# Reordering the tensor engine's work inside an attention chunk: Y1 after the state update, both next grams at the end, x ahead of V

### Which function is being tuned?

```python
def _attn_ref(q, k, v, beta):          # q, k, v: (4, 8, 768, 48)
    k_n = k / (np.linalg.norm(k, axis=-1, keepdims=True) + 1e-06)
    state = np.zeros((B, H, D, D))
    for t in range(S):
        kt, vt, bt = (k_n[:, :, t], v[:, :, t], beta[:, :, t, None])
        y[:, :, t] = np.einsum('bhd,bhde->bhe', q[:, :, t], state)
        v_old = np.einsum('bhde,bhd->bhe', state, kt)
        state = state + bt[:, :, :, None] * np.einsum('bhd,bhe->bhde', kt, vt - v_old)
    return y
# then: x = _moe_ref(y ...); return _moe2_ref(x ...)
```

### Which lines change?

In a chunk TensorE now runs x before V, then S, `turn`, U (its first half after the first of the two copies R), `logit` and the second `turn`, D, and only then Y1 and Y2; then the first gram half, z, `logit` and the second gram half. One gram half that stood between S and `turn` is gone from there. ScalarE puts the copy of x into P ahead of the copies R, lets St wait for Y1, and moves `diagonal(c + 4)` from the middle of chunk c to its end, behind the copies Zs and first block. VectorE gets other shares of inversion work between its gram evictions, and evicts both halves of a chunk's gram near each other. GpSimd's masks and the loads of kq follow the new order.

```diff
-SHARE = (7.5, 3.0, 6.4)
+SHARE = (12.0, 3.5, 1.0)
...
         def _(act):
...
             for c in range(NC):
+                x_out(c)
                 act.wait_ge(s_rf, c + 1)
                 for p in range(2):
                     nc.scalar.copy(R[:, :, p], pieces(pY[:, p, 0:DM])).then_inc(s_r, 1)
-                x_out(c)
                 if c:
                     turn(2 * c - 2)
-                if c and c + 4 < NC:
-                    diagonal(c + 4)
-                if c:
-                    logits_out(2 * c - 2)
                 for p in range(2):
                     act.wait_ge(s_uf, 2 * c + p + 1)
                     nc.scalar.copy(U[:, :, p], pieces(pB[:, p, 0:DM])).then_inc(s_u, 1)
+                if c:
+                    logits_out(2 * c - 2)
+                if c:
+                    turn(2 * c - 1)
                 if c in NORM_AT:
                     squares(NORM_AT[c])
-                if c:
-                    turn(2 * c - 1)
                 act.wait_ge(s_df, c + 1)
+                act.wait_ge(s_y1, c + 1)
...
                     logits_out(2 * c - 1)
-                else:
-                    diagonal(4)
+                if c + 4 < NC:
+                    diagonal(c + 4)
...
             work = steps(1)
-            advance(work, 3.5)
-            gram_out(4, 0, True)
             advance(work, SHARE[0])
             gram_out(4, 1, True)
             sums(3)
-            advance(work, 2.0)
-            gram_out(5, 0)
+            gram_out(5, 0, True)
+            gram_out(5, 1, True)
             scales(3)
-            advance(work, 2.0)
             for c in range(1, NC):
-                if c + 4 < NC:
-                    gram_out(c + 4, 1, True)
                 if c % 2:
                     advance(work, 1000.0)
...
                 advance(work, SHARE[2])
+                if c + 5 < NC:
+                    gram_out(c + 5, 1, True)
...
         def _(pe):
...
             for c in range(NC):
+                if c:
+                    x_part(c)
                 pe.wait_ge(s_vs, c + 1)
...
                 ins.then_inc(s_v, 1)
                 if c:
-                    x_part(c)
                     pe.wait_ge(s_se, 2 * c)
...
                 ins.then_inc(s_rf, 1)
-                if c == 0:
-                    gram(8)
-                elif c + 4 < NC:
-                    gram(2 * c + 9)
                 if c:
                     turn(2 * c - 2)
-
-                pe.wait_ge(s_r, 2 * c + 2)
-                ... (Y1: 64 matmuls, then_inc(s_y1))
-                if c:
-                    logit(2 * c - 2)
 
                 pe.wait_ge(s_p, c + 1)
                 pe.wait_ge(s_q, min(2 * c + 10, 2 * NC) if c else 9)
                 for p in range(2):
+                    pe.wait_ge(s_r, 2 * c + p + 1)
...
                     ins.then_inc(s_uf, 1)
                 if c:
+                    logit(2 * c - 2)
                     turn(2 * c - 1)
...
                 ins.then_inc(s_df, 1)
+
+                ... (Y1: 64 matmuls, then_inc(s_y1))
...
                     gram(2 * c + 10)
                 if c + 1 < NC:
                     z_part(c + 1)
-                if c:
+                if c == 0:
+                    gram(10)
+                else:
                     logit(2 * c - 1)
-                else:
-                    gram(10)
+                if c + 5 < NC:
+                    gram(2 * c + 11)
```

More of the change, by code:

```diff
@@ L219, in _ @@
                     if c + KRING < NC:
-                        if part:
-                            sp.wait_ge(s_uf, 2 * c + 2)
-                        else:
+                        if not part:
                             sp.wait_ge(s_y1, c + 1)
@@ L292, in _ @@
                     mask(c, a)
+            for a in range(2):
+                mask(4, a)
             values(1)
             keys(1)
-            for a in range(2):
-                mask(4, a)
-            for c in range(NC):
-                if c + 4 < NC:
-                    window()
-                    if c + 5 < NC:
-                        mask(c + 5, 0)
+            window()
+            mask(5, 0)
+            window()
+            mask(5, 1)
+            window()
+            mask(6, 0)
+            for c in range(1, NC):
                 if c % 2:
-                    for i, op in enumerate((values, keys)):
+                    for op in (values, keys):
                         if c // 2 + 1 < NC // 2:
@@ L313, in _ @@
                     mask(c + 5, 1)
-                if c % 2 == 0 and c:
+                if c % 2 == 0:
                     if c in NORM_AT:
@@ L317, in _ @@
                     keys(c + 1)
+                if c + 5 < NC:
+                    window()
+                    if c + 6 < NC:
+                        mask(c + 6, 0)
         @block.scalar
@@ L544, in _ @@
                     gram_out(c, a)
+            gram_out(4, 0)
             work = steps(1)
-            advance(work, 3.5)
-            gram_out(4, 0, True)
             advance(work, SHARE[0])
@@ L632, in _ @@
             x_part(0)
+            gram(8)
             pe.wait_ge(s_wr, 16)
@@ L693, in _ @@
                 ins.then_inc(s_df, 1)
+                for u in order:
+                    for e in range(2):
+                        ins = nc.tensor.matmul(pY[half(e), parity(u), place(u)], kq[half(e), sk, u, C:2 * C],
+                                               own(St, half(e), u), start=(u in (0, 4)), stop=False,
+                                               skip_group_check=True)
+                ins.then_inc(s_y1, 1)
                 pe.wait_ge(s_y1, c + 1)
```

### What does the profiler show before the change?

The page is one execution under the profiler, slowest core; times in us unless marked ns, Lnnn a source line. Parts: engine busy times, 40 slices in busy tenths (PEclk is TensorE's granted clock), DMA queues, the critical chain, the costliest instruction groups (busy, mean ns, idle before and its releaser), DMA issues. The chain is left out here.

```text
span 958.0 us, 22786 instructions
## 1 busy us (share of the span) xinstructions
PE 837.5 (87%) x9716; PEld 742.9 (78%) x9716; DVE 471.4 (49%) x864; ACT 354.3 (37%) x620; POOL 130.0 (14%) x148
## 2 busy tenths in 40 slices
PE   3187789889981599999859999999999999999998
PEld 3066677778771499999848888888888888888887
DVE  5989878887107365666535542323223223223222
ACT  3044444553541256455454632322322142242111
POOL 4032131330200323434400000000000000000000
PEclk9599878995995699999959999999999999999999
DMA  8525343422118546666530002002002001001001
GB/s 294 205 85 173 114 146 113 130 92 71 61 60 340 204 173 233 207 223 233 188 99 1 1 1 66 1 1 67 1 1 66 0 0 33 0 0 31 3 1 34
DMA packets 28865, 89.80 MB, mean 94 GB/s; under 512 B 4176, under 2 KB 16592, under 8 KB 26096
## 3 DMA queue, kind: packets, MB, share of 16 engines
q1 hardware_dynamic: 26032, 80.73, 24.9%
q0 software_dynamic: 2432, 7.47, 2.4%
q10 hardware_dynamic: 320, 0.39, 0.1%
HBM read 71.29 MB, written 17.30 MB: 92 GB/s over the span
## 5 line engine op out<-in xcount | busy, mean ns | idle before, releaser
L1433 PE MATMUL pg<-xT,wg 128*128 128x512 f32 x648 | 165.0, 398 | 1.7 <-DVE xT L1361 1.7
L1415 PE MATMUL po<-wo,hh 128*128 128x384 f32 x864 | 163.7, 337 | 0.1
L1371 DVE TENSOR_TENSOR hf<-pv,sil 128x512 f32<-128x512 f32 x72 | 49.8, 692 | 227.9 <-PE pv L1433 200.9
L1433 PE MATMUL pv<-xT,wv 128*128 128x512 f32 x648 | 159.6, 391 | 0.0
L1415 PEld LDWEIGHTS po<-wo,hh 128*128 128x128 f32 x864 | 153.1, 188 | 5.6 <-DVE hh L1373 0.4
L1433 PEld LDWEIGHTS pv<-xT,wv 128*128 128x128 f32 x648 | 122.5, 189 | 26.4
L1433 PEld LDWEIGHTS pg<-xT,wg 128*128 128x128 f32 x648 | 121.1, 190 | 26.4 <-DVE xT L1361 3.0
L1316 ACT CAST hh<-hf 128x512 fp32r<-128x512 f32 x72 | 44.7, 621 | 152.3 <-DVE hf L1371 152.3
L1312 ACT ACTIVATE sil<-pg 128x512 f32<-128x512 f32 x72 | 43.2, 600 | 151.3 <-PE pg L1433 151.2
L1373 DVE TENSOR_TENSOR hh<-hf,hh 128x512 fp32r<-128x512 f32 x72 | 49.9, 693 | 49.5 <-ACT hh L1316 49.5
L1151 PE MATMUL ph<-xh,w1h 128*128 128x256 f32 x576 | 71.9, 287 | 2.1 <-DVE xh L1100 2.1
(11 more groups left out here) (187 smaller groups left out, 1015.6 us busy)
## 6 DMA issues: line engine op xcount, KB each, us to landing
w1s<-in_w SPq DMA_DIRECT2D x9, 1536.0 KB, 6.9
w2s<-in_w SPq DMA_DIRECT2D x9, 1536.0 KB, 6.2
kq<-in_kq SPq DMA_DIRECT2D x24, 512.0 KB, 4.2
kn<-in_ktok SPq DMA_DIRECT2D x12, 384.0 KB, 5.6
vt<-in_vtok SPq DMA_DIRECT2D x12, 384.0 KB, 3.7
ktok<-in_ktok SPq DMA_DIRECT2D x12, 384.0 KB, 4.1
x_gather<-xs SPq DMA_DIRECT2D x24, 192.0 KB, 2.4
x_next<-xs SPq DMA_DIRECT2D x24, 192.0 KB, 2.6
```

The source lines that it names most:

```text
L1371: v.tensor_tensor(hf[:], pv[f % 2][:], sil[:], ALU.mult).then_inc(s_hf, 1)
L1415: ins = nc.tensor.matmul(po[j][:, 0:DM], a[:, j * 128:(j + 1) * 128], w[:, f, :], start=(f == 0 and n == 0), stop=(f == K2 - 1 and n == 2))
L1433: ins = nc.tensor.matmul(ps[:], a[:, k, c], x[:, k, :], start=(k == 0 and n == 0), stop=(k == KD - 1 and n == 2))
```

### What were the times without the change?

| what | value |
|---|---|
| median of 3 runs | 959.81 us (959.42 to 967.41) |
| the profiled execution's own time | 959.74 us |
| its span | 958.0 us |
| PE, DVE, ACT, POOL busy | 837.5, 471.4, 354.3, 130.0 us |
| mean granted TensorE clock | 0.921 |
| first copy R of chunks 0 to 11 | 61.02, 79.77, 102.19, 125.29, 148.78, 167.07, 186.77, 204.69, 224.54, 245.10, 258.94, 276.11 us |
| PE busy and granted clock, 184 to 201 us | 15.79 of 17.00 us, 0.90 |
| PE busy and granted clock, 218 to 235 us | 16.85 of 17.00 us, 0.50 |
| DVE busy, 95 to 112 and 218 to 235 us | 15.26 and 15.52 of 17.00 us |
| DVE busy, 252 to 278 us | 0.00 us |

### What was predicted before the run?

Attention, loaded nearly equally by TensorE's list and VectorE's inversions, was to take three pairs of 120 to 126 us (120.5 before), a fourth of 31 to 37 (37.9), 1 us less in last chunks: about 3 us less, 957 us, range 946 to 970.

### Did it help?

New time over old: 1.0423, so slower.

The changed kernel takes 996.84 us (median of 4 runs, 993.01 to 1000.74), the kernel before, run beside it, 959.62 us: 37 us more, a ratio of 1.0423 (95% interval 1.037 to 1.0475). The profiled execution took 999.46 us with a span of 997.7 us.

A forecast was written before the change was run, and what follows sets the result against it.

The forecast's parts named there:

- U would no longer stand behind gram evictions: Attention stage, TensorE: U no longer stands behind Y1 and a gram whose eviction it waits for; even service would give 34 us pairs.
- VectorE would stand for the diagonal copy and TensorE behind it: Chunks 1, 3 and 5: diagonal copy ends about 4 us after z, delaying inversion and gram eviction; TensorE idles 8 us.
- two dense chunks of 15.5 to 16 us and this wait make a pair of 40 us, 41 or 42 with a fallen clock: First three pairs of chunks: dense chunks plus the 8 us wait, together 120 to 126 us where they took 120.5.
- the length of the old kernel's first two pairs: Old pairs of 44.7 and 40.0 us: said to be longer because U and the grams wait for gram evictions.
- the fourth pair takes 31 to 37 us: Fourth pair of chunks: no second gram to wait for, bound by the inversion, 31 to 37 us against 37.9.
- the late chunks gain 0.5 us each from the better covered R copy: Late chunks: R's copy better covered, about 0.5 us in each; 1 us from the last chunks in the sum.
- The strongest way to the slower side: Each 8 us stall leaves the clock at half; pairs 44 us, kernel 970 us; slower by over 1% had chance 0.23.

### Why was the prediction wrong?

The prediction was 957 us, no change that matters, and the kernel takes 996.84 us, 37 us more than before.

Main cause. Two things that the change moved beside the order of the matmuls, and that hide each other. One: the copy of a gram's diagonal, for which VectorE's next inversion waits, stands at the end of ScalarE's list of a chunk, and the gram eviction that TensorE's second gram of the chunk needs stands behind that inversion's start. Two: both halves of the next kq load, 1 MB, start behind Y1, together with the ktok load and four stores, and in this burst the next block of TensorE's own instructions comes late, so that TensorE stops. With the copy put back early the kernel took 983.5 us, with the kq loads alone put off to behind S of the next chunk 992.7, with both 966.8: 30 of the 37 us are these two. Each undone after the other is worth more than each alone (25.8 us against 13.3 for the copy, 16.7 against 4.2 for the loads). A stop of 3.59 us that lay under one of the waits for the copy is part of this; the rest of it was not traced. The 4 us of the loads alone are within the spread of the runs; the other differences are not.

In what follows a pair is two chunks, for which VectorE makes one inversion, and a dry stretch is a stop of TensorE in the middle of its list in which it waits for no other engine (the profile's "issue"). A kernel "with the loads moved" has its kq loads behind S of the next chunk.

- That U would no longer stand behind gram evictions: right. Three such waits of the old kernel, 0.89, 0.61 and 2.95 us, are gone.
- That VectorE would stand for the diagonal copy and TensorE behind it: right, and the size too. The prediction had 8 us in chunks 1, 3 and 5; the trace has 8.16, 8.77 and 8.16 us. With the late copy as the only change to the old kernel, that one took 983.7 us, 24 more.
- That two dense chunks of 15.5 to 16 us and this wait make a pair of 40 us, 41 or 42 with a fallen clock: this is the step that failed. The pairs took 52.0, 57.2 and 47.8 us, so two chunks without the wait took 40 to 48 us, not 31 to 32. Such a dense chunk leaves room for full-clock matmuls alone (the old chunk with neither gram nor inversion took 13.8 us, and two grams are 1.07 us each), and the clock was given 1 to 2 us a pair. In the trace each wait of 8 us leaves 6.7 to 6.9 us at or near half clock (V 2.93 us instead of 1.56, gram 1.99 instead of 1.07), which costs 3.4 us, and the first two pairs have dry stretches of 4.02, 4.97 and 3.02 us besides, with another 6.5 and 9.5 us at a granted clock of 0.51 and 0.50 behind the first two. The Trainium skill, page "TensorE: Matmul & The Clock Gate", section "What's actually happening", says that the throttled state is the default and activity releases it; the trace agrees, with TensorE busy for 6.56 of 6.80 us at a granted clock of 0.53 behind the wait of 8.77 us, and at 1.00 over the 12 us after that.
- The dry stretches were not in the sum at all, though the old trace has them, 14.2 us in all, the longest 3.22 us. The prediction laid the length of the old kernel's first two pairs to waits for gram evictions. There is one such wait in the two, of 2.95 us; dry stretches take 5.2 us of the first pair and 3.9 us of the second. In the new order, in bursts in which the DMA engines are busy at 0.79 to 1.06, they became 4.02, 4.97 and 3.02 us in chunks 3, 4 and 5, and one of 3.59 us came to light in chunk 3 when the wait above it was taken away. Moving 1 MB out of the burst halved them, 26.8 to 13.3 us with the copy early; with the copy late it took the three from 4.02, 4.97 and 3.02 to 0.21, 0.88 and 0.85 us. That TensorE's instructions arrive late is shown by the traces: all 110 dry stretches of the eight kernels lie whole numbers of steps of 126.8 matmuls apart in the list, and each ends 1.0 to 1.6 us behind the landing of a 16 KB instruction transfer. The transfer itself is short (0.94 and 0.96 us for the stops of 4.02 and 4.97 us); it starts late, 1.6 and 2.5 us after TensorE has stopped, where for the changed kernel's stops under 1.4 us it starts 1.0 to 2.5 us ahead of the stop. The Trainium skill, page "Runtime: NRT & Kernel Launch", section "Instruction fetch mechanics", says that each engine's instructions are refilled over DMA in 16 KiB blocks, and that crossing a block is mostly hidden; the 16 KB agree with the trace, the hiding does not, and here the measurement decides. What holds the transfer back inside a burst no view shows. The same loads late in the old order cost nothing (955.95 us): its dry stretches sum to 16.4 us, some longer and some shorter than before; why they balance there stays open.
- The start-up was left out: the forecast began with the Zs copy of chunk 2, which came 6.7 us later, at 102.87 us. It still came 6.2 us later with both causes undone. It follows waits for gram evictions and the half clock behind them; VectorE's new order, which decides when those evictions come, was not tested by itself.
- That the fourth pair takes 31 to 37 us: right, at 33.8 us.
- That the late chunks gain 0.5 us each from the better covered R copy: wrong. Before, chunk 9 waited 0.50 us for R and 0.19 us for U and took 13.8 us; now it waits 0.35 us for the logits copy, 0.20 for R and 0.50 for Zs, and takes 14.9 us (from 283.90 to 298.82). Chunks 9 and 10 together take 31.2 us where they took 31.0.
- The strongest way to the slower side was named with the right mechanism, a clock left at half behind each stall, and priced at 44 us a pair and 970 us in all, where the first three pairs took 48 to 57: the dry stretches were missing there too.

### What carries over to other kernels?

Before a copy is moved to the end of an engine's list, follow what waits for it through every in-order engine: one 1.24 us copy moved by half a chunk held VectorE for up to 13.5 us and TensorE for 8.8. When a chunk is near dense, price a stop of TensorE as the stop plus half of the slow stretch behind it, which was 7 to 15 us here, and look for stretches in which it waits for nothing the profile shows. If they recur at fixed steps of its list, with an instruction transfer landing just ahead of each end, a burst of loads and stores can make them longer. And undo suspects together as well as alone: here one alone gave 4 us and the other 13, both gave 30.

### What did the runs show of the hardware?

- TensorE at half clock or near it for 6.8 us behind a stop of 8.77 us, for 9.5 us behind one of 4.97 us, for 15.4 us behind one of 2.92 us (with the diagonal copy early and the loads moved), and, in the kernel before, at a mean of 0.64 for 4.7 us behind one of 1.01 us: how long the slow stretch lasts does not follow the length of the stop. It was nearly fully busy in each of these stretches.
- The same instruction list ran dry at the same instructions in two kernels whose timing differed by up to 12 us, for nearly the same time each (4.02 and 3.79, 4.97 and 4.71, 3.02 and 3.03 us). In all eight kernels, with the old order and the new, the places lie whole numbers of steps of 126.8 matmuls apart, and not at each of them does TensorE stop: the changed kernel has 13 dry stretches in some 270 us, of 0.16 to 4.97 us.
- A load of kq that landed in 4.2 us (median) before takes 6.2 us in the changed kernel, and ktok 7.2 instead of 4.1. With both kq halves behind S, away from ktok and the stores, and the copy early, kq takes 6.4 us and ktok 4.1: so the longer time of kq does not need the ktok load and the stores beside it. The page's rows of the changed kernel (tile, issues, KB each, us to landing):

```profile
kq<-in_kq SPq DMA_DIRECT2D x24, 512.0 KB, 6.2
...
ktok<-in_ktok SPq DMA_DIRECT2D x12, 384.0 KB, 7.2
```
